# A fused attention, Fourier-mixing and MLP kernel: input loads in another order at the start, and the last tiles' normalisation moved

## Chip, core and metric

One NeuronCore of one Trainium2 chip runs the whole program in one launch. The metric is device time in microseconds (us) of that core, the median of three runs. A profiled execution of the same program gives the trace.

## What is computed

The inputs are q, k and v of shape (4 batches, 8 heads, 576 positions, 64), all float32, and four weight matrices of two MLP blocks. Cut to what matters:

```python
scores = q @ k.T / 8                       # banded: position i sees i-63 .. i
attn   = softmax(scores + mask) @ v        # per head
x      = attn as (4, 576, 512)
u      = x + real(fft(fft(x, axis=1), axis=2))
un     = (u - mean(u)) / sqrt(var(u) + 1e-6)
x1     = u + relu(un @ w_ch1) @ w_ch2      # 512 -> 2048 -> 512
u2     = x1 + token mixing of x1           # 576 -> 256 -> 576
out    = u2 + relu(u2 @ w_ch1') @ w_ch2'   # 512 -> 1536 -> 512
```

## The kernel before

The program is written by hand, engine by engine. Each engine's instructions stand in one list and wait on counting semaphores; there is no scheduler, so the order in the source is the order of execution.

**Attention, in 20 slots.** A tile is up to 128 positions of one batch; a batch has five (128, 128, 128, 128 and 64 rows of queries and keys), so there are 20 tiles, n = 0 to 19, with b, t = divmod(n, 5). In slot n, TensorE (PE) does `scores(n+1)` (line 725), the transpose of the queries of tile n+4 (`transpose_qk(n+4, 0)`, L702), `values(n-1)` (probabilities times v, L749), `transpose_probs(n)` (L736) and the transpose of the keys of tile n+4. VectorE (DVE) adds the mask (`masked(n+1)`, L1194), takes the row maximum (L1200), and divides by the row sum (`normalise(n-1)`, L1209 to L1214). ScalarE (ACT) copies transposed queries and probabilities out of PSUM and computes the exponentials (`probs(n+1)`, L994). The scores and the transposed probabilities share PSUM banks 0 and 1, so `transpose_probs(n)` waits until `masked(n+1)` has read the scores.

**The Fourier transform between them.** When a batch is through, its tiles are folded into even and odd sums (GpSimd, called POOL: `fold_end`, `even`; DVE: `odd`, L1222 and L1224), split into a high and a low part for the matrix products (ACT `eo_high`; DVE `eo_low`, L1233), multiplied along the sequence (`seq`, five units a batch, results split by `y_high` and `y_low`, L1238) and along the channels (`channels`, three parts a batch). These pieces are spread over the slots of the next batches. POOL splits the two tables of the transform (`seq_raw`, `ch_raw`) into high and low parts at L510 and L512; the first `seq` stands in slot 6.

**Loads.** All go through SyncE's (SP's) one queue, in the order of the source. `load_qk(n)` loads queries and keys of tile n (256 KB each for a full tile, in pieces of 64 floats) and waits until tile n-5's have been transposed; `load_v(n)` loads the values of tile n and waits until `values(n-5)` is done.

**The way into the first MLP.** The first block of 384 rows of u is read back from memory while attention still runs (`load_block`, after slot 14's other loads). DVE takes its statistics (`prepare(0, 0, 0)` to `prepare(0, 0, 3)`: `BATCH_NORM_STATS2`, L1259, three times, then aggregate and L1268), ACT its square root (`deviation`, L1008, which needs another function table than the exponential), DVE the reciprocal (`scale`, L1275 to L1283), POOL the three normalised pieces (L600). PE transposes each piece (`flip`, L682), ACT copies the high part (`flip_hi`, L945), DVE subtracts for the low part (`flip_lo`, L1306). Before, all three transposes use PSUM bank 2, so each waits for `flip_lo` of the one ahead. Then `mlp_products` begins: `hidden(0)`, `output(0)` and so on (L657 to L659), with the last pieces of the transform between them (`last_transform`). `hidden(0)` of the first block waits for all three `flip_lo`; `last_transform(0)` waits for `xs_ready` of all 20 tiles.

## Time and profile before

| what | us |
|---|---|
| median of three runs (lowest, highest) | 958.07 (954.95, 961.29) |
| the profiled execution's own time | 957.75 |
| its span, first to last instruction | 955.9 |
| PE busy in the span | 919.8 (96%) |
| DVE, ACT, POOL busy | 326.9, 231.7, 177.8 |

The span is cut into 40 slices of about 24 us on the page. PE is busy for nine tenths or more in nearly all slices after the seventh; the first seven, the attention, are the ones where it is not. The granted clock of PE is at its higher level almost everywhere. In the timeline, a row gives start, duration, engine, line, operation, output and inputs, and in brackets the idle time ahead of it on its engine with what ended it.

### The profile page before, as it was taken

The page shows a single profiled execution, that of the slowest core. Times are in us where ns is not written, and L with a number is a line of the kernel's source. Part 1 is how long each engine was busy: PE and PEld are TensorE (multiplying, and loading weights), DVE is VectorE, ACT ScalarE, POOL GpSimd, SP SyncE. Part 2 cuts the span into 40 slices and gives each one's busy share as a digit, 9 for nine tenths or more (in the row PEclk, how much of TensorE's full clock was granted, in tenths as well). Part 3 has the DMA queues.
Part 4 walks back from the last instruction along what each step waited for, and adds up shares of the span by engine and source line. Part 5 has one row for each costly group of instructions (what it writes and reads, how often), then busy time and mean ns, then how long its engine had stood idle before and what let it go on. Part 6 is the DMA issues. An engine that isn't in the chain of part 4 may idle for free.

```text
span 955.9 us, 14503 instructions
## 1 busy us (share of the span) xinstructions
PE 919.8 (96%) x5778; PEld 823.5 (86%) x5778; DVE 326.9 (34%) x587; ACT 231.7 (24%) x536; POOL 177.8 (19%) x195
## 2 busy tenths in 40 slices
PE   7689997999999999999999999999999999999997
PEld 6578876989998998989999998879899999998996
DVE  5578795336222222222222222551222222221211
ACT  4577773223111111111111111211111111111110
POOL 0345667756000000000000594000000000000000
PEclk9899997999999999999999999999999999999999
DMA  9998636041100100100101544861010101010000
GB/s 203 225 206 194 167 91 203 29 165 56 67 1 1 67 1 1 67 1 23 44 1 49 173 128 153 261 216 34 1 67 1 66 0 66 0 66 1 34 1 34
DMA packets 113357, 75.49 MB, mean 79 GB/s; under 512 B 75856, under 2 KB 90896, under 8 KB 113300
## 3 DMA queue, kind: packets, MB, share of 16 engines
q1 hardware_dynamic: 112660, 72.59, 27.4%
q0 software_dynamic: 640, 2.10, 0.6%
q8 instruction: 42, 0.69, 0.3%
q14 instruction: 15, 0.12, 0.0%
HBM read 55.78 MB, written 18.88 MB: 78 GB/s over the span
## 4 chain that ended last, share of the span: by engine, by line
PE 88%; DVE 3%; DMA 3%; SPq 3%; issue 2%; ACT 1%; POOL 0%; DVEq 0%; ACTq 0%
PE ps L657 27%; PE ps L659 26%; PE ps L658 26%; PE ps L749 2%; PE ps L682 2%; PE ps L702 2%; PE ps L725 2%; PE ps L736 1%; SPq L359 1%; DMA yd<-x_out 1%; DMA u_out<-yd 1%; SPq L349 1%; PE ps L665 1%; DMA k_in<-in_k 1%; DMA ubE<-u_out 1%
## 5 line engine op out<-in xcount | busy, mean ns | idle before, releaser
L1391 DVE SCALAR_TENSOR_TENSOR hl<-ps,hh 128x384 fp32r<-128x384 f32 x168 | 93.7, 557 | 428.1 <-ACT hh L1110 428.1
L657 PE MATMUL ps<-unh,w1h 128*128 128x384 f32 x672 | 229.3, 341 | 1.5 <-DVE unl L1306 1.4
L659 PE MATMUL ps<-unh,w1l 128*128 128x384 f32 x672 | 226.3, 337 | 0.0
L658 PE MATMUL ps<-unl,w1h 128*128 128x384 f32 x672 | 225.7, 336 | 0.0
L1110 ACT ACTIVATE hh<-ps 128x384 fp32r<-128x384 f32 x168 | 82.7, 492 | 518.2 <-PE ps L659 518.2
L659 PE MATMUL ps<-w2h,hl 128*128 128x512 f32 x504 | 199.3, 395 | 0.0
L658 PE MATMUL ps<-w2l,hh 128*128 128x512 f32 x504 | 198.9, 395 | 0.0
L657 PE MATMUL ps<-w2h,hh 128*128 128x512 f32 x504 | 195.9, 389 | 0.0
L657 PEld LDWEIGHTS ps<-unh,w1h 128*128 128x128 f32 x672 | 126.3, 188 | 8.1 <-issue 1.9
L658 PEld LDWEIGHTS ps<-unl,w1h 128*128 128x128 f32 x672 | 126.3, 188 | 5.0
L659 PEld LDWEIGHTS ps<-unh,w1l 128*128 128x128 f32 x672 | 126.1, 188 | 0.0
L659 PEld LDWEIGHTS ps<-w2h,hl 128*128 128x128 f32 x504 | 94.5, 188 | 20.1
L658 PEld LDWEIGHTS ps<-w2l,hh 128*128 128x128 f32 x504 | 94.5, 188 | 16.3
L657 PEld LDWEIGHTS ps<-w2h,hh 128*128 128x128 f32 x504 | 94.7, 188 | 15.4
L510 POOL CAST w1h<-w_raw 128x512 fp32r<-128x512 f32 x28 | 18.1, 646 | 292.5 <-DMA w_raw<-in_moe_w_ch 292.4
L994 ACT ACTIVATE sc<-sc,smax 128x128 f32<-128x128 f32 (+1 forms) x160 | 49.0, 399 | 0.9 <-DVE smax L1200 0.8
L1306 DVE TENSOR_TENSOR unl<-ps,unh 128x512 fp32r<-128x512 f32 x36 | 24.9, 691 | 61.1 <-ACT unh L945 61.1
L945 ACT CAST unh<-ps 128x512 fp32r<-128x512 f32 x36 | 21.1, 586 | 71.0 <-PE ps L682 71.0
L512 POOL TENSOR_TENSOR w1l<-w_raw,w1h 128x512 fp32r<-128x512 f32 x28 | 37.3, 1333 | 2.3
L1194 DVE TENSOR_TENSOR sc<-ps,mask 128x1024 f32<-128x1024 f32 (+1 forms) x20 | 24.4, 1218 | 10.7 <-PE ps L725 10.7
L1003 ACT COPY pT<-ps 128x512 f32<-128x512 f32 (+1 forms) x40 | 20.0, 548 | 29.8 <-PE ps L736 29.8
L736 PE MATMUL ps<-ident,sc 128*128 128x128 f32 (+1 forms) x160 | 21.5, 281 | 5.7 <-issue 5.7
(126 smaller groups left out, 905.1 us busy)
## 6 DMA issues: line engine op xcount, KB each, us to landing
w_raw<-in_moe_w_ch SPq DMA_DIRECT2D x56, 256.0 KB, 4.0
v_in<-in_v SPq DMA_DIRECT2D x28, 256.0 KB, 4.7
xt<-x_out SPq DMA_DIRECT2D x20, 256.0 KB, 3.5
ub<-u_mid SPq DMA_DIRECT2D x6, 768.0 KB, 4.6
x_out<-ub SPq DMA_DIRECT2D x6, 768.0 KB, 3.6
q_in<-in_q SPq DMA_DIRECT2D x16, 256.0 KB, 4.8
k_in<-in_k SPq DMA_DIRECT2D x16, 256.0 KB, 5.5
yd<-x_out SPq DMA_DIRECT2D x16, 256.0 KB, 3.7
```

The source lines that it names most:

```text
L512: pool.tensor_tensor(lo, raw, hi.bitcast(F32), ALU.subtract).then_inc(done, 1)
L657: mm(out_, lhs[0], rhs[0], start=first, stop=False)
L658: mm(out_, lhs[0], rhs[1], start=False, stop=False)
L659: return mm(out_, lhs[1], rhs[0], start=False, stop=last)
L736: last = nc.tensor.transpose(ps[:, half, P * g:P * g + rows], sc[0:rows, n % 2, 4 * half + g, :], ident[0:rows, 0:rows])
L945: act.copy(unh[slot][:, :, P * s_:P * s_ + P], ps[:, bank, :].rearrange("p (a b) -> p a b", b=P))\
L994: last = act.activation(sc[0:rows, n % 2, g, :], sc[0:rows, n % 2, g, :], ACT.Exp, bias=smax[0:rows, n % 4, g:g + 1])
L1003: act.copy(pT[:, n % 2, 4 * half:4 * half + 4, 0:rows], ps[:, half, :].rearrange("p (g b) -> p g b", b=P)[:, :, 0:rows]).then_inc(pT_copie ...
L1110: act.activation(hh_[:, j % 2, :], ps[:, j % 2, 0:BLK], ACT.Relu).then_inc(m["h_hi"], 1)
L1194: tt(sc[0:rows, i, :, :], ps[0:rows, 0:2, :].rearrange("p a (g b) -> p (a g) b", b=P), m_, ALU.add)\
L1306: tt(unl[slot][:, :, P * s_:P * s_ + P], ps[:, bank, :].rearrange("p (a b) -> p a b", b=P), unh[slot][:, :, P * s_:P * s_ + P].bitcast(F32 ...
L1391: nc.vector.scalar_tensor_tensor(hl_[:, j % 2, :], ps[:, j % 2, 0:BLK], 0.0, hh_[:, j % 2, :].bitcast(F32), ALU.max, ALU.subtract)\
```

## The change

1. The first loads stand in another order in SP's list. Queries and keys of tile n+4 now stand ahead of the values of tile n; the sequence table stands behind the queries and keys of tile 7 and the values of tile 3; the values of tile 4 stand in slot 0 behind the queries and keys of tile 8, and the mirror indices and the channel table in slot 1 behind those of tile 9.
2. `eo_low(0, 2)` on DVE moves from slot 4 to slot 5, behind `odd(0, 0)`.
3. The statistics of the first MLP block move one slot earlier on DVE (slots 15 and 16 in place of 16 and 17); the square root on ACT moves to slot 16, with a small exponential behind it.
4. The three normalised pieces are computed on DVE (`normal`, the tensor_scalar that later blocks use, L1290 before) in place of POOL: two in slot 18, one after `normalise(18)`.
5. In the last slot PE does `channels(2, 0)` first, then two transposes of normalised pieces back to back into banks 2 and 7, then the last probabilities; the third transpose waits for the first low part alone. ACT and DVE follow in that order, and `y_high(2, 4)` stands ahead of `probs(19)`.

```diff
+            load_qk(4)
             load_v(0)
-            load_qk(4)
+            load_qk(5)
             load_v(1)
-            load_qk(5)
+            load_qk(6)
             load_v(2)
+            load_qk(7)
+            load_v(3)
             sp.dma_start(seq_raw[:, :, :, :], dft_seq_d).then_inc(seq_in, 16)
-            load_qk(6)
-            load_v(3)
-            load_qk(7)
-            load_v(4)
-            sp.dma_start(mirror[:, :, :], mirror_d).then_inc(mirror_set, 16)
-            sp.dma_start(ch_raw[:, :, :], dft_ch_d).then_inc(ch_in, 16)
             for n in range(TILES):
...
+                if n == 0:
+                    load_v(4)
+                if n == 1:
+                    sp.dma_start(mirror[:, :, :], mirror_d).then_inc(mirror_set, 16)
+                    sp.dma_start(ch_raw[:, :, :], dft_ch_d).then_inc(ch_in, 16)
...
-                if n == TILES - 1:
-                    for s_ in range(SUB):
-                        if s_ == 0:
-                            pool.wait_ge(mC["ln"], 2 * SUB + 5)
-                        if s_ == 2:
-                            pool.wait_ge(mC["unT_ready"], 1)
-                        pool.tensor_scalar(un[:, s_ % 2, :], ub[0][:, s_, :], st[:, s_, 6:7], st[:, s_, 10:11],
-                                           ALU.subtract, ALU.mult).then_inc(mC["un_ready"], 1)
...
                 if n == TILES - 1:
-                    flip(mC, 0, 0, 1, bank=2)
+                    channels(LAST - 1, 0)
+                    flip(mC, 0, 0, 0, bank=2, banks=2)
+                    flip(mC, 0, 0, 1, bank=7, banks=2)
...
-                if n == TILES - 2:
-                    flip(mC, 0, 0, 0, bank=2)
-            channels(LAST - 1, 0)
-            flip(mC, 0, 0, 2, bank=2)
+            flip(mC, 0, 0, 2, bank=2, banks=2)
             values(TILES - 1)
...
+                if n == TILES - 2:
+                    y_high(b - 1, 4)
                 probs(n + 1)
-                if n == TILES - 3:
-                    deviation(0, 0)
...
+                if n == TILES - 4:
+                    deviation(0, 0)
+                    act.activation(st[:, 0, 12:13], mask[:, 0, 0:1], ACT.Exp)
...
-                    eo_low(b, 2)
-                if n == TILES - 4:
+                    if b >= 1:
+                        eo_low(b, 2)
+                if n == TILES - 5:
                     prepare(0, 0, 0)
                     prepare(0, 0, 1)
-                if n == TILES - 3:
+                if n == TILES - 4:
                     prepare(0, 0, 2)
                     prepare(0, 0, 3)
                 if n == TILES - 2:
-                    prepare(0, 0, 5)
+                    scale(0, 0)
+                    normal(0, 0, 0)
+                    normal(0, 0, 1)
```

SP's list at the start, before, from the queries of tile 3 on (`v_in_69` and `v_in_63` hold the values of tile 0, `v_in_70` and `v_in_64` those of tile 1; the 64-row loads are tile 4):

```order
9 L349 DMA q_in<-in_q 128x8x64
10 L349 DMA k_in<-in_k 128x8x64
11 L359 DMA v_in_69<-in_v 1x8x64
12 L359 DMA v_in_69<-in_v 64x8x64
13 L359 DMA v_in_63<-in_v 128x8x64
14 L349 DMA q_in<-in_q 64x8x64
15 L349 DMA k_in<-in_k 64x8x64
16 L359 DMA v_in_70<-in_v 128x8x64
17 L359 DMA v_in_64<-in_v 128x8x64
18 L349 DMA q_in<-in_q 128x8x64
```

The same stretch of SP's list in the changed kernel:

```order
9 L349 DMA q_in<-in_q 128x8x64
10 L349 DMA k_in<-in_k 128x8x64
11 L349 DMA q_in<-in_q 64x8x64
12 L349 DMA k_in<-in_k 64x8x64
13 L359 DMA v_in_69<-in_v 1x8x64
14 L359 DMA v_in_69<-in_v 64x8x64
15 L359 DMA v_in_63<-in_v 128x8x64
16 L349 DMA q_in<-in_q 128x8x64
17 L349 DMA k_in<-in_k 128x8x64
18 L359 DMA v_in_70<-in_v 128x8x64
```

Queries and keys of tile 4 moved ahead of tile 0's values, and those of tile 5 ahead of tile 1's.

DVE's list in slot 18, before, from `y_low(2, 3)` to the second `flip_lo` (`st` are the statistics, `yl` the low part of a sequence unit, `unl_105` the low part of the transposed pieces):

```order
167 L1238 TENSOR_TENSOR yl<-ps,yh 128x322
168 L1275 RECIPROCAL st<-st 128x3
169 L1277 TENSOR_TENSOR st<-st 128x3
170 L1279 TENSOR_TENSOR st<-st 128x3
171 L1281 TENSOR_SCALAR st<-st 128x3
172 L1283 TENSOR_TENSOR st<-st 128x3
173 L1238 TENSOR_TENSOR yl<-ps,yh 1x322
174 L1209 TENSOR_SCALAR rsum<-ps 128x8
175 L1211 RECIPROCAL rsum<-rsum 128x8
176 L1214 TENSOR_TENSOR xs_3_84<-ps,rsum 128x2x4x64
177 L1306 TENSOR_TENSOR unl_105<-ps,unh_103 128x4x128 x2
```

The same stretch in the changed kernel, from the last of the five small instructions of `scale` on:

```order
172 L1279 TENSOR_TENSOR st<-st 128x3
173 L1286 TENSOR_SCALAR un<-ub_107,st 128x512 x2
174 L1234 TENSOR_TENSOR yl<-ps,yh 1x322
175 L1205 TENSOR_SCALAR rsum<-ps 128x8
176 L1207 RECIPROCAL rsum<-rsum 128x8
177 L1210 TENSOR_TENSOR xs_3_84<-ps,rsum 128x2x4x64
178 L1286 TENSOR_SCALAR un<-ub_107,st 128x512
179 L1302 TENSOR_TENSOR unl_105<-ps,unh_103 128x4x128 x2
```

Two of the `un` pieces now stand ahead of the last `y_low`, and the third ahead of the low parts.

PE's list in the last slot of the changed kernel, from the last unit of `channels(2, 0)` to the first product of `values(19)`:

```order
566 L651 MATMUL ps<-chh,yh 128x258
567 L652 MATMUL ps<-chl,yh 128x258
568 L653 MATMUL ps<-chh,yl 128x258
569 L676 MATMUL ps<-ident,un 128x128 x8
570 L730 MATMUL ps<-ident,sc 128x128 x8
571 L676 MATMUL ps<-ident,un 128x128 x4
572 L743 MATMUL ps<-v_in_68,pT 64x65
```

Before, four of these eight transposes of `un` stood ahead of `values(18)`, four behind it, and the channels behind the transposed probabilities.

## Rows read from the trace of the kernel before

**Rows 1.** The page's head line.

```profile
span 955.9 us, 14503 instructions
```

**Rows 2.** The waits, one row: who waited for whom, total us, times, longest.

```profile
PE ps L702 <- DMA k_in<-in_k: 8.6, 5, 2.4
```

**Rows 3.** Timeline of PE, slots 0 to 5: query transposes and scores.

```profile
17.85 0.43 PE L702 MATMUL ps<-ident,q_in 64*128 64x64 f32 x4 [0.98 <-DMA k_in<-in_k]
...
22.62 0.63 PE L702 MATMUL ps<-ident,q_in 128*128 128x128 f32 x4 [1.34 <-DMA k_in<-in_k]
...
29.39 0.63 PE L702 MATMUL ps<-ident,q_in 128*128 128x128 f32 x4 [2.01 <-DMA k_in<-in_k]
...
35.41 0.63 PE L702 MATMUL ps<-ident,q_in 128*128 128x128 f32 x4 [1.85 <-DMA k_in<-in_k]
...
38.80 1.10 PE L725 MATMUL ps<-kT,qT 64*64 64x128 f32 x32 [0.50 <-issue]
42.27 1.09 PE L702 MATMUL ps<-ident,q_in 128*128 128x128 f32 x4 [2.37 <-DMA k_in<-in_k]
...
48.03 1.30 PE L725 MATMUL ps<-kT,qT 64*64 64x128 f32 x32
```

**Rows 4.** Windows: stretch, busy us by engine, then PEclk, DMA share, GB/s.

```profile
40.00:44.00 4.00, 1.73 (x17) 1.43 (x19) 2.40 (x2) 1.52 (x5) 0.00 (x0) 0.71 1.35 213
44.00:48.00 4.00, 4.00 (x36) 3.53 (x35) 1.06 (x3) 1.36 (x3) 1.37 (x2) 0.50 1.05 192
...
142.00:146.00 4.00, 0.31 (x2) 0.32 (x3) 1.43 (x8) 3.77 (x10) 2.44 (x2) 0.76 1.00 291
...
150.00:154.00 4.00, 3.34 (x16) 3.37 (x17) 2.08 (x4) 1.68 (x3) 3.21 (x5) 0.50 0.78 192
```

**Rows 5.** Timeline: POOL's split of the sequence table, DVE in slot 5.

```profile
27.27 0.72 POOL L510 CAST seqh<-seq_raw 128x644 fp32r<-128x644 f32 x1 [26.83 <-DMA seq_raw<-in_dft_seq]
...
32.66 1.55 POOL L512 TENSOR_TENSOR seql<-seq_raw,seqh 128x644 fp32r<-128x644 f32 x1
...
50.70 0.69 DVE L1233 TENSOR_TENSOR eol_end<-eo_end,eoh_end 65x514 fp32r<-65x514 f32 x1 [0.87 <-ACT eoh_end L1018]
51.32 1.21 DVE L1194 TENSOR_TENSOR sc<-ps,mask 128x1024 f32<-128x1024 f32 x1
```

**Rows 6.** Timeline of DVE: the mask of slot 16, the statistics in slots 16 and 17.

```profile
124.72 1.21 DVE L1194 TENSOR_TENSOR sc<-ps,mask 65x1024 f32<-65x1024 f32 x1
...
130.03 1.28 DVE L1259 BATCH_NORM_STATS2 st<-ub 128x6 f32<-128x512 f32 x2
...
137.28 1.09 DVE L1268 TENSOR_SCALAR st<-st 128x3 f32<-128x3 f32 x1
```

**Rows 7.** Timeline of the last slot, up to the MLP's first product.

```profile
142.09 0.48 DVE L1238 TENSOR_TENSOR yl<-ps,yh 128x322 fp32r<-128x322 f32 x1
...
143.29 0.17 DVE L1283 TENSOR_TENSOR st<-st 128x3 f32<-128x3 f32 x1
143.56 6.19 POOL L600 TENSOR_SCALAR un<-ub,st 128x512 f32<-128x512 f32 x3 [5.22 <-DVE st L1283]
...
145.69 1.12 PE L682 MATMUL ps<-ident,un 128*128 128x128 f32 x4 [3.70 <-POOL un L600]
...
146.74 2.00 PE L749 MATMUL ps<-v_in,pT 128*64 128x65 f32 x32
...
150.66 1.09 PE L682 MATMUL ps<-ident,un 128*128 128x128 f32 x4 [1.92 <-DVE unl L1306]
...
156.38 1.15 PE L749 MATMUL ps<-v_in,pT 128*64 128x65 f32 x32
...
158.92 0.41 PE L657 MATMUL ps<-unh,w1h 128*128 128x384 f32 x1 [1.39 <-DVE unl L1306]
```

**Rows 8.** Prices on DVE: a group (busy us, mean ns) and one line (ns min/median/max).

```profile
L1290 DVE TENSOR_SCALAR un<-ub,st 128x512 f32<-128x512 f32 x15 | 8.0, 538 | 0.0
...
L1224 DVE TENSOR_TENSOR eo<-eo x8: 424/1379/1393, 49.4 to 160.6; 128x255 f32<-128x255 f32 x8
```

More of the change, by code:

```diff
@@ L1060, in _ @@
                     y_high(b - 1, 0)
+                if n == TILES - 4:
+                    deviation(0, 0)
+                    act.activation(st[:, 0, 12:13], mask[:, 0, 0:1], ACT.Exp)
                 if t == 2 and b >= 1:
                     y_high(b - 1, 2)
-                if t == 3 and b >= 1:
+                if t == 3 and 1 <= b < LAST:
                     y_high(b - 1, 4)
@@ L1069, in _ @@
             flip_hi(act, mC, 0, 0, 0, bank=2)
-            flip_hi(act, mC, 0, 0, 1, bank=2)
+            flip_hi(act, mC, 0, 0, 1, bank=7)
             copy_probs(TILES - 1)
+            flip_hi(act, mC, 0, 0, 2, bank=2)
             z_sine(LAST - 1, 0)
             eo_high(LAST, 2)
-            flip_hi(act, mC, 0, 0, 2, bank=2)
             eo_high(LAST, 1)
@@ L1339, in _ @@
                     odd(b - 1, 0)
+                    if b == 1:
+                        eo_low(0, 2)
                 if t == 2 and b >= 1:
@@ L1353, in _ @@
                 if n == TILES - 2:
-                    prepare(0, 0, 5)
+                    scale(0, 0)
+                    normal(0, 0, 0)
+                    normal(0, 0, 1)
             y_low(LAST - 1, 4)
             normalise(TILES - 2)
+            normal(0, 0, 2)
             flip_lo(mC, 0, 0, 0, bank=2)
-            flip_lo(mC, 0, 0, 1, bank=2)
+            flip_lo(mC, 0, 0, 1, bank=7)
             odd(LAST, 1)
+            flip_lo(mC, 0, 0, 2, bank=2)
+            combine(LAST - 1, 0)
             eo_low(LAST, 2)
-            combine(LAST - 1, 0)
-            flip_lo(mC, 0, 0, 2, bank=2)
             normalise(TILES - 1)
```

## The prediction

> **What bounds the kernel now.** I start from the page's head line: a span of 955.9 us [rows 1]; the profiled execution itself took 957.75, so 1.85 us lie around the span. PE is busy for 96% of it, and what it lacks lies in the attention, the first 159 us. The change touches nothing behind that, so the question is how much earlier the first product of the MLP, at 158.92 [rows 7], starts. The waits come next: PE waits five times, 8.6 us in total, for loaded keys [rows 2]. PE's timeline shows where: ahead of the query transposes of tiles 4 to 8, 0.98, 1.34, 2.01, 1.85 and 2.37 us [rows 3]. One such slot, from transpose to next scores, takes 35.41 to 38.80, 3.39 us; the next one, with work of the same kind, takes 42.27 to 48.03, 5.76 us [rows 3]. The windows say why: the granted clock is 0.71 in 40 to 44 us and 0.50 in 44 to 48 [rows 4], the lower of the two levels (1.2 against 2.4 GHz), after the idle 2.37 us. So that fall cost 2.4 us. The timeline of the last slot, read last, shows the second hole: PE waits 3.70 us for POOL's first normalised piece, 1.92 for a low part, 1.39 for the last one, and does much of the rest at the lower level (32 products of values in 2.00 us, where the next 32 take 1.15) [rows 7]; the clock is 0.76 in 142 to 146 and still 0.50 in 150 to 154 [rows 4].
>
> **The loads.** A full tile of queries and keys is 512 KB, one of values 386, 512, 256, 512 and 510 KB, the sequence table 966, the channel table with the mirror indices 775; these come from the shapes. Between the arrivals that PE waited for, 22.62 minus 17.85 = 4.77 us for 1024 KB of small pieces (tile 1's values, tile 5's queries and keys), and 35.41 minus 29.39 = 6.02 us for another 1024 KB [rows 3]: 215 and 170 KB a us; I take 190. From 22.62 to 29.39 came 768 KB of small pieces (4.0 us) and the sequence table, so the table took 2.7; from 35.41 to 42.27 came 1022 KB of them (5.4 us) and the channel table, so that took 1.5. Now subtract what no longer stands ahead of each. Tile 4's arrival loses 386 KB: 15.8. Tile 5's loses 512 KB: 19.9. Tile 6's loses tile 2's values and the sequence table, 1.4 + 2.7: 25.3. Tile 7's loses 512 KB and that table, 2.7 + 2.7: 30.0. Tile 8's loses tile 4's values and the channel table, 2.7 + 1.5: 38.1.
>
> PE's slots against these: in slots 0 to 3 the chain of mask, exponential, transpose and copy is then the bound, at some 4.2 to 4.7 us a slot (a slot of before less its wait: 26.3 to 32.5 less 2.0), so scores stand at about 19.5, 24.2, 28.5 and, after 0.5 us of waiting for tile 7, 33.4. Scores take 1.1 us, PE is idle from 34.5 to 38.1, longer than the 2.37 us behind which the clock fell before. I take it to fall again: slot 4 runs its 5.76 us, and the gain at scores(6) is 42.27 minus 38.1 = **4.2 us**. If it holds, the slot takes 3.39 and the gain is 6.6. The bounds: with 170 KB a us the later loads gain less idle time back but every removed KB is worth more, 4.6; with 215, 3.7. Values arrive later than before for tiles 0, 1, 2 and 4, by up to 512 KB (2.7 us), but values(n-1) is wanted one slot behind queries and keys n+4: tile 3's arrive before tile 8's queries. That costs nothing.
>
> From slot 5 on DVE counts. Taking `eo_low(0, 2)` out of slot 4's list frees its 0.87 us wait and 0.69 us ahead of the mask at 51.32 [rows 5], on which the transposed probabilities hang: up to 1.6 gained, less the 0.7 that it costs one slot later. Against it stands POOL: it split the sequence table from 27.27 to 34.2 [rows 5]; the table now lands behind tile 3's values, at about 35, and the splits run to 42, so POOL's fold of batch 0 lies beside DVE's `odd(0, 1)`. The line L1224 takes 0.42 us alone and 1.39 otherwise [rows 8]. I take +0.3 gained for the three together, between -0.8 and +0.9. **Start: 4.5 us**, own bounds 3 to 7.5. After slot 6 the loads run ahead (tile 11's queries are due about 51 and wanted at 59), so nothing takes it back.
>
> **Slots 15 to 18.** Two statistics, 1.28 us [rows 6], now stand ahead of the mask of tile 17, which starts at 124.72 [rows 6] straight behind DVE's folding; the transposed probabilities follow it. That **costs 1.3 us**. Where they stood, and where the aggregate and the 1.09 us of L1268 [rows 6] stood in slot 17, PE was at its sequence products with some slack, so their leaving gives nothing to PE there: 0, at best 0.3. On ACT the square root with its two table changes moves to a place where it waited for PE anyway: 0 while that cover holds; without it the second load would cost about 1 us.
>
> **The last slot**, in the clock of before plus 1.3. DVE: `y_low(2, 3)` starts at 142.09 and `scale` ends at 143.46 [rows 7]: 144.8. Two normalised pieces of 538 ns [rows 8]: 145.9 (on POOL three took 6.19 [rows 7]). The last `y_low`: 146.4. PE: the last unit of channels, 146.8; two transposes at the full level, half of 1.12 [rows 7] each: 147.9; probabilities, no longer than values(19)'s 1.15: 149.0. Meanwhile DVE: `normalise(18)` about 1.2, third piece 0.54, two low parts of 0.7: 149.5. ACT copies the third transpose: 150.3; `odd(3, 1)` 1.1 with 0.7 of the last low part ends at 151.6 at best. POOL folds batch 3 at that moment; I add 0.4 for it: **hidden(0) at 152.0**, 6.9 earlier than 158.92. Then `last_transform(0)` wants `normalise(19)`, which on DVE stands behind the last low part, `combine` and `eo_low`, 2.7 us behind, while hidden(0) takes 2.2: 0.4 lost. **End: 6.5 us**, the 1.3 counted. Bounds: 8.5 if nothing of DVE meets POOL and the third low part is ready with values(19); 4.5 if the third piece and the fold each wait for a whole POOL instruction.
>
> On those meetings: L1224's 424 and 1379 ns [rows 8] differ by what POOL does beside it. The Trainium skill ("SBUF — State Buffer", section "Who interferes with whom") says that a VectorE instruction with two SBUF inputs, or in a two-port mode, and a GpSimd instruction that reads SBUF exclude each other for the whole instruction, and whoever issues first wins. By that rule, the trace agrees; a `normal` that comes second to POOL's fold would wait for all of it, which is the lower bound of the end just given.
>
> **Sum.** 957.75 - 4.5 - 6.5 = 946.75 for the profiled execution; the median of before lies 0.3 above its profile, so 958.07 - 11.0 = **947.0**.
>
> **Rivals.**
> - *The clock holds in slot 4.* For it: no other PE wait is left ahead of it, where before four stood in a row. Against: 3.6 us idle, and in the last slot it fell within 3.7 us of idleness behind full work [rows 4, 7]. Price 2.4 us more, and half a microsecond if DVE meets POOL less: 944.5.
> - *Only the end gains.* The queue serves loads less in order than I assume, or the chain of mask and exponential needs 6 us a slot when loads don't hold it. For it: the rates of 170 and 215 differ by a quarter. The start then gives about 1: 950.5.
> - *DVE gives the end back.* All of normalisation is now on the engine that also masks and folds; if every piece meets POOL, the end gives 2 at most in place of 6.5: 951.5.
> - *The clock stays low*, the case on the slower side. Place: slots 4 to 9. Each slot at the lower level costs 2.4 us (5.76 against 3.39 [rows 3]). The gain of 11 holds one such slot already; from five more on, the kernel is slower; six would give 947 + 14.4 = 961.4. Against it: before, the clock was up again by the slot after. The Trainium skill ("TensorE: Matmul & The Clock Gate", section "HAM oscillation — how this bites in real kernels") warns that short groups of products between waits for loads start at the low rate group after group; by that rule this rival would be right for a kernel that waits in each slot.
> - *The order does nothing*: excluded by the lists of instructions, which do differ as shown.
>
> **How the numbers follow.** The forecast 0.52, the clock holding 0.25, only the end 0.12, DVE gives back 0.08, slow clock 0.03. A measurement of this kernel tells about 1% (9.6 us, that is below 948.5 or above 967.7). The forecast's own range is 944 to 950, some three quarters of it below 948.5: 0.39; the holding clock adds 0.25, the second rival 0.01: faster 0.65, slower 0.02, same 0.33. The range of 8 in 10 takes in the bounds of start and end, 7.5 + 8.5 at one side, and 1 + 4.5 at the other, cut by the little left there: 941 to 952.5.
>
> **What would show it.** Right: query transposes of tiles 4 to 7 with at most half a microsecond of waiting, the one of tile 8 at about 38 behind some 3.5 us of it, granted clock 0.5 in 40 to 44; the mask of tile 17 about 1.3 us later than the gain would have it; three `un` pieces of 0.54 on DVE; PE without a gap over 1 us in the last slot, at clock 1.0; hidden(0) near 147.5. Wrong: waits of PE for values, `odd(0, 1)` or `normal` at 1.4 us or more, a second low clock behind slot 5, or a first PE wait for weights behind hidden(0).

## The result and the profile after

The changed kernel takes 947.95 us in the median of four runs (947.34 to 949.77), the kernel before 959.0 in the four beside it; the ratio is 0.9892, with a 95% interval of 0.9855 to 0.993. The forecast was 947.0, with a range of 941 to 952.5; it took a change of about 1% as the least that a measurement tells. The ratio is a change of 1.1%; the end of its interval nearer to 1 is one of 0.7%. The profiled execution took 949.77 us. Line numbers behind L600 are 4 to 8 lower in the changed kernel: transposes of queries and keys are L696, scores L719, transposed probabilities L730, values L743, the mask L1190, the low parts of the fold L1229.

The head line, to compare with [rows 1]:

```profile
span 948.0 us, 14501 instructions
```

The waits, the row that answers to [rows 2]: five waits for keys have become two.

```profile
PE ps L696 <- DMA k_in<-in_k: 4.1, 2, 3.5
```

PE's timeline in slots 1 to 6, against [rows 3]. A wait of 0.57 for tile 5 is left, none for tiles 4, 6 and 7; then PE waits 3.53 us for tile 8.

```profile
20.98 0.63 PE L696 MATMUL ps<-ident,q_in 128*128 128x128 f32 x4 [0.57 <-DMA k_in<-in_k]
...
33.25 1.10 PE L719 MATMUL ps<-kT,qT 64*64 64x128 f32 x32 [0.50 <-issue]
37.89 1.08 PE L696 MATMUL ps<-ident,q_in 128*128 128x128 f32 x4 [3.53 <-DMA k_in<-in_k]
...
43.06 1.10 PE L719 MATMUL ps<-kT,qT 64*64 64x128 f32 x32 [0.50 <-issue]
...
49.17 1.09 PE L719 MATMUL ps<-kT,qT 64*65 64x128 f32 x16 [0.55 <-issue]
...
53.88 1.07 PE L730 MATMUL ps<-ident,sc 128*128 128x128 f32 x8 [1.94 <-issue]
...
58.06 0.64 PE L651 MATMUL ps<-seqh,eoh 128*128 128x322 f32 x1 [0.78 <-DVE eol L1229]
```

Scores of tile 6, which stood at 48.03 [rows 3], stand at 43.06, 4.97 earlier. The windows show the clock at its lower level twice (columns: stretch, busy us of PE, PEld, DVE, ACT, POOL, then PEclk, DMA share, GB/s):

```profile
40.00:44.00 4.00, 3.50 (x62) 3.09 (x58) 2.46 (x5) 2.22 (x7) 3.92 (x6) 0.84 1.10 285
44.00:48.00 4.00, 2.46 (x52) 2.19 (x44) 3.93 (x4) 2.09 (x8) 1.57 (x2) 1.00 0.68 134
54.00:58.00 4.00, 3.29 (x18) 2.88 (x17) 2.77 (x4) 3.36 (x9) 3.92 (x4) 0.62 1.37 218
58.00:62.00 4.00, 3.94 (x41) 3.09 (x41) 1.76 (x5) 1.60 (x5) 1.76 (x2) 0.53 1.35 223
142.00:146.00 4.00, 3.25 (x27) 2.91 (x26) 3.56 (x10) 2.11 (x7) 1.16 (x3) 1.00 0.96 273
150.00:154.00 4.00, 4.00 (x25) 3.68 (x26) 3.86 (x8) 0.80 (x2) 3.40 (x3) 1.00 0.58 181
```

The fall after the wait for tile 8 is short: in 40 to 44 the clock is 0.84 where [rows 4] had 0.71, and in 44 to 48 it is 1.00 where it was 0.50. A second fall, at 54 to 62 (slots 6 and 7; slot n begins with scores of tile n+1), was not there before: PE's window of 58 to 62 in the kernel before reads

```profile
58.00:62.00 4.00, 2.74 (x19) 1.00 1.28 211
```

(PE's busy time, PEclk, DMA share, GB/s). In the last slot the clock now holds in both windows. POOL's split of the sequence table and DVE in slots 5 and 6, against [rows 5]:

```profile
34.86 0.72 POOL L512 CAST seqh<-seq_raw 128x644 fp32r<-128x644 f32 x1 [34.41 <-DMA seq_raw<-in_dft_seq]
...
40.23 1.55 POOL L514 TENSOR_TENSOR seql<-seq_raw,seqh 128x644 fp32r<-128x644 f32 x1
```

```profile
43.21 1.86 DVE L1218 TENSOR_TENSOR eo<-xs,xs 128x512 f32<-128x512 f32 x1
...
51.42 1.22 DVE L1229 TENSOR_TENSOR eol_end<-eo_end,eoh_end 65x514 fp32r<-65x514 f32 x1
52.57 1.21 DVE L1190 TENSOR_TENSOR sc<-ps,mask 65x1024 f32<-65x1024 f32 x1
```

The table comes 7.6 us later, POOL's fold of batch 0 lies beside DVE's, and DVE's `odd(0, 1)` takes 1.86 us in place of 0.69. The low part takes 1.22 us, in front of a mask. The statistics, against [rows 6]:

```profile
122.67 1.27 DVE L1255 BATCH_NORM_STATS2 st<-ub 128x6 f32<-128x512 f32 x2
123.87 1.20 DVE L1190 TENSOR_TENSOR sc<-ps,mask 65x1024 f32<-65x1024 f32 x1
```

The last slot, against [rows 7]. The transposes no longer wait for POOL, and the longest wait of PE is 0.85 us.

```profile
142.94 1.00 DVE L1286 TENSOR_SCALAR un<-ub,st 128x512 f32<-128x512 f32 x2
...
145.63 1.37 DVE L1286 TENSOR_SCALAR un<-ub,st 128x512 f32<-128x512 f32 x1 [0.26 <-PE ps L676]
```

```profile
144.93 1.09 PE L676 MATMUL ps<-ident,un 128*128 128x128 f32 x8
145.86 1.04 PE L730 MATMUL ps<-ident,sc 128*128 128x128 f32 x8
147.75 0.63 PE L676 MATMUL ps<-ident,un 128*128 128x128 f32 x4 [0.85 <-DVE unl L1302]
148.31 1.15 PE L743 MATMUL ps<-v_in,pT 128*64 128x65 f32 x32
150.00 0.41 PE L651 MATMUL ps<-unh,w1h 128*128 128x384 f32 x1 [0.55 <-DVE unl L1302]
```

And the prices, against [rows 8]: the normalised piece is 586 ns in the mean of 18, drawn up by the third one's 1.37 us.

```profile
L1286 DVE TENSOR_SCALAR un<-ub,st 128x512 f32<-128x512 f32 x18 | 10.4, 586 | 0.3 <-PE ps L676 0.3
```

**The account in four marks.** The starts of scores and of the first MLP product, read off PE's timeline of each kernel, give a ledger (us). Here s(n) is the start of the scores of tile n and h that of hidden(0); "s(8) to s(17)" and its like are the time between two marks, the other columns are points in time. Left out is s(18) to s(19), which is 5.53 to 5.55 in every row:

| profiled execution | s(6) | s(8) | s(8) to s(17) | s(17) to s(18) | s(19) to h | h | span |
|---|---|---|---|---|---|---|---|
| before | 48.03 | 62.41 | 61.10 | 6.97 | 22.90 | 158.92 | 955.9 |
| changed | 43.06 | 59.17 | 62.29 | 8.16 | 14.85 | 150.00 | 948.0 |
| changed, again | 41.71 | 57.16 | 62.64 | 8.15 | 14.86 | 148.36 | 946.1 |
| e1 loads only | 42.55 | 58.90 | 62.57 | 6.98 | 22.73 | 156.72 | 954.3 |
| e2 end only | 48.63 | 63.02 | 61.10 | 8.17 | 14.86 | 152.69 | 950.3 |
| e3 filling | 41.23 | 56.89 | 62.65 | 8.16 | 14.87 | 148.11 | 946.1 |
| e4b statistics later | 41.55 | 57.59 | 61.10 | 6.98 | 15.76 | 146.97 | 944.7 |
| e5 low part in slot 4 | 41.78 | 58.63 | 61.09 | 8.18 | 14.86 | 148.30 | 946.7 |
| e6 pieces on POOL | 41.61 | 57.39 | 62.60 | 8.17 | 16.13 | 149.83 | 947.7 |
| e7 one bank | 40.63 | 56.66 | 62.28 | 8.14 | 17.38 | 150.00 | 947.8 |
| e8 filling, low part behind | 40.89 | 55.29 | 61.12 | 8.15 | 14.86 | 144.96 | 942.8 |
| e9 all | 40.77 | 54.95 | 61.10 | 6.95 | 15.76 | 144.31 | 942.2 |
| e10 low part behind | 42.93 | 56.76 | 61.09 | 8.15 | 14.87 | 146.41 | 944.8 |
| e11 tile 8 behind | 38.31 | 55.76 | 62.60 | 8.17 | 14.87 | 146.94 | 944.6 |

Changed against before, profile against profile: 4.97 gained up to s(6), 1.73 lost to s(8), 1.19 lost to s(17), 1.19 lost for the statistics, 8.05 gained in the last slot; hidden(0) is 8.92 earlier. The second execution of the same changed kernel has it 10.56 earlier, with everything from s(17) to hidden(0) alike within 0.02.

### The profile page after: what moved, and what is told of

Read it like the earlier page. It is cut to its first block, busy times and chain, and to the rows that moved or that the text cites. A ratio compares the mean times of both kernels' runs of the same rounds, so it can differ in the third digit from the quotient of the medians.

```text
span 948.0 us, 14501 instructions
## 1 busy us (share of the span) xinstructions
PE 918.2 (97%) x5778; PEld 821.5 (87%) x5778; DVE 330.4 (35%) x590; ACT 231.6 (24%) x537; POOL 172.5 (18%) x192
## 4 chain that ended last, share of the span: by engine, by line
PE 88%; SPq 4%; DMA 3%; DVE 2%; issue 2%; ACT 0%; DVEq 0%; ACTq 0%
PE ps L651 27%; PE ps L653 27%; PE ps L652 27%; PE ps L743 2%; PE ps L719 2%; SPq L349 2%; PE ps L676 2%; PE ps L730 1%; PE ps L696 1%; DMA yd<-x_out 1%; SPq L359 1%; DMA k_in<-in_k 1%; DMA u_out<-yd 1%; DMA ubE<-u_out 1%; DVE xdl L948 1%
## 5 line engine op out<-in xcount | busy, mean ns | idle before, releaser
L1190 DVE TENSOR_TENSOR sc<-ps,mask 128x1024 f32<-128x1024 f32 (+1 forms) x20 | 24.4, 1218 | 11.3 <-PE ps L719 11.3
L730 PE MATMUL ps<-ident,sc 128*128 128x128 f32 (+1 forms) x160 | 20.0, 268 | 7.7 <-issue 7.7
```

The costliest lines, as they stand in the source:

```text
L730: last = nc.tensor.transpose(ps[:, half, P * g:P * g + rows], sc[0:rows, n % 2, 4 * half + g, :], ident[0:rows, 0:rows])
L1190: tt(sc[0:rows, i, :, :], ps[0:rows, 0:2, :].rearrange("p a (g b) -> p (a g) b", b=P), m_, ALU.add)\
```

## The experiments

Theory A at this point: the two falls of the clock, the one in slot 4 and the one from 54 us on (which the expectations place in slot 7), eat part of what the loads give. Theory B: it is DVE's low part and its meetings with POOL. The ratios below are against the kernel before, run beside each; 0.001 is 1 us, and intervals are some 0.002 to 0.003 to either side. The trace's ledger is the finer measure, but each row of it is a single execution.

**e1, loads only.** The kernel before with the new load list.

```diff
+            load_qk(4)
             load_v(0)
-            load_qk(4)
+            load_qk(5)
             load_v(1)
...
+                if n == 0:
+                    load_v(4)
+                if n == 1:
+                    sp.dma_start(mirror[:, :, :], mirror_d).then_inc(mirror_set, 16)
+                    sp.dma_start(ch_raw[:, :, :], dft_ch_d).then_inc(ch_in, 16)
```

> The kernel before with the new order of loads alone; slots 15 to 19 and the place of the low part of batch 0 as before. Theory A (start and end are separate gains, about 2.0 us of the start being left from tile 8 on, and 6.9 minus 1.2 in the slots behind): 956 to 957 us, that is 1.5 to 3 us under the kernel before. If the fall of the clock in slot 7 comes from DVE's low part in slot 5, it is not there in this kernel, since that part is again in slot 4, and 4 to 5 us are kept: 953.5 to 955. Rival (the loads do nothing for the end, because the sequence chain of the later batches absorbs an earlier start): 958.5 to 959.5. Scores of tile 6 at 43 to 44.5 by every theory but the last. Values of tile 2 on may be late: then PE waits for them by more than 0.5 us.

Measured: 955.15 us, ratio 0.9962 (0.9946 to 0.9978), 3.6 us under before by the ratio and a little more than theory A had. hidden(0) comes 2.20 earlier. The clock falls here too, and behind slot 4 it does so twice (0.69 in 48 to 52, 0.61 in 60 to 64), though the low part stands in slot 4 again: so that part in slot 5 is not needed for a later fall. PE waits for no values.

```profile
36.00:40.00 4.00, 3.21 (x37) 0.50 1.23 190
...
48.00:52.00 4.00, 3.45 (x28) 0.69 1.34 224
```

**e2, end only.** The changed kernel with the load list of before and the low part in slot 4.

```diff
...
-                if n == 1:
-                    sp.dma_start(mirror[:, :, :], mirror_d).then_inc(mirror_set, 16)
-                    sp.dma_start(ch_raw[:, :, :], dft_ch_d).then_inc(ch_in, 16)
...
-                    if b >= 1:
-                        eo_low(b, 2)
+                    eo_low(b, 2)
```

> The changed kernel with the order of loads of before, and the low part of batch 0 in slot 4 again; the new slots 15 to 19 are kept. If the parts are separate: the last slot gives 6.9, and 1.2 of statistics goes off: 5.7 to 6.9 us under the kernel before, 952 to 953.5 us. hidden(0) near 152.0 to 153.2. Rival (the end's gain hangs on the earlier start, because the arrival of tile 8 shifts which POOL instruction DVE's pieces meet): under 4 us, 955 or more.

Measured: 952.27 us, ratio 0.9936 (0.9913 to 0.996): 6.1 us, and hidden(0) at 152.69, 6.23 earlier. The end stands by itself. The two parts' ratios, 0.0038 and 0.0064, add to 0.0102, the change's own is 0.0108: separate gains, as far as the ratios tell. At hidden(0) they add to 8.43, against 8.92 and 10.56 in two executions of the change.

**c1, the changed kernel again**, as a partner for the next three.

> The changed kernel once more, unchanged, so that the three below are compared with it on one chip: 947.3 to 949 us, 0.987 to 0.991 of the kernel before. Scores of tile 9 near 59.2 if the second fall of the clock belongs to it in every execution; near 57.5 if it is an accident of the profiled one.

Measured: 947.15 us, ratio 0.9885 (0.9866 to 0.9904). What the expectation calls tile 9 is tile 8 (59.17 in the first profile); here it is at 57.16. Behind slot 4 the low level is in other places, at the start of slot 6 and again in slot 7:

```profile
48.00:52.00 4.00, 3.94 (x52) 0.62 1.22 232
...
56.00:60.00 4.00, 3.48 (x49) 0.73 1.32 225
```

So a later fall is there in both executions, but its place and price (s(6) to s(17) 78.09 against 78.40, before 75.48) are not the program's alone.

**e3, filling.** PE's wait for tile 8 is filled with products nobody reads (256 columns each, not 512 as the expectation says).

```diff
+                if n == 4:
+                    keep_busy(24)
```

> The changed kernel with 24 products of 512 columns whose result nobody reads, on PE in slot 4 ahead of the transposes of the queries of tile 8: they fill the 3.5 us in which it waits for them. Theory A (the fall of the clock in slot 4 costs 2.4 us, and the next one in slot 7 is a matter of its own): scores of tile 8 unchanged, scores of tile 6 at 40.7 to 41.5 in place of 43.06; the fall in slot 7 may eat half of it: 1.2 to 2.4 us under the changed kernel, 945.5 to 946.8. Theory B (the slots 5 to 7 are bound by DVE and the exchange with POOL, not by PE's clock): tile 8's scores at about 59 either way and the time unchanged, 947.5 to 948.5. If the 24 products outlast the wait, it is slower by what they overrun, under 1.5 us.

Measured: 947.31 us, ratio 0.9878 (0.9854 to 0.9902). The 24 products last 3.13 us, the queries come without a wait, and the first fall is gone:

```profile
34.40 3.13 PE L659 MATMUL ps<-warm 128*128 128x256 f32 x24
37.56 0.63 PE L696 MATMUL ps<-ident,q_in 128*128 128x128 f32 x4
```

```profile
36.00:40.00 4.00, 3.98 (x56) 1.00 0.94 169
...
56.00:60.00 4.00, 3.75 (x45) 0.65 1.21 219
```

The same filling stands in e8 and e9, and in none of the three does the clock fall in slot 4; without it it fell there in seven of eight executions whose loads stand in this order and whose PE list of slot 4 is the changed kernel's (e7 is the eighth). That shows that the idle time made the first fall. Filling brings 1.8 us at s(6) against the first profile and 0.5 against the second, and a later fall follows all the same. At the median it is 1 us or less, under what the expectation wanted; filling alone is no cure.

**e4b, statistics later.** Slots 16 and 17 again, the last slot as changed. The small exponential behind the square root reads `ident` in place of `mask`, as the mask's memory is filled with weights by then.

```diff
-                if n == TILES - 4:
+                if n == TILES - 3:
                     deviation(0, 0)
...
-                if n == TILES - 5:
+                if n == TILES - 4:
                     prepare(0, 0, 0)
...
```

> The changed kernel with the four statistics of the last slots one tile later again (in slots 16 and 17) and the deviation behind them; the last slot as changed. Theory (two statistics of 1.28 us ahead of the mask of tile 17 hold the transposed probabilities, and with them the end, by 1.2 us): 0.8 to 1.2 us under the changed kernel. Rival (the aggregate and the square root with its table loads now meet the masks and exponentials of tiles 18 and 19, which have less slack): the same price is paid one slot later, within 0.5 us of the changed kernel.

Measured: 946.11 us, ratio 0.9869 (0.9848 to 0.989), 1.04 under c1: by the time alone, the theory. The ledger says otherwise. s(17) to s(18) is indeed 1.17 shorter (6.98 against 8.15), but s(19) to hidden(0) is 0.90 longer: the values of the last slot now wait for `xs`, behind the statistics. e9 has the same edit and the same 15.76, and the row reads

```profile
135.43 1.15 PE L743 MATMUL ps<-v_in,pT 128*64 128x65 f32 x32 [0.95 <-DVE xs L1212]
```

Net, the edit is worth 0.27 us; the other 1.1 at hidden(0) comes from ahead of s(17), where this execution's clock did not fall in slot 7. Here the marks bear the rival out, and the median overstated the gain.

**e5, low part in slot 4.**

```diff
-                    if b == 1:
-                        eo_low(0, 2)
...
-                    if b >= 1:
-                        eo_low(b, 2)
+                    eo_low(b, 2)
```

> The changed kernel with the low part of batch 0's end in slot 4 again. In the changed kernel it stands in slot 5 ahead of the mask of tile 7, is stretched beside POOL from 0.7 to 1.2 us, and PE waits 1.9 us for the transposed probabilities behind it. Theory A (that delay makes the second fall of the clock): scores of tile 9 at 57 to 58 in place of 59.2, 1 to 2 us under the changed kernel. Rival (POOL's fold of batch 0 comes late, since the sequence table arrives later: in slot 4 the low part would wait for it for over 1 us ahead of the mask of tile 6, and PE idles there instead): the clock falls one slot earlier or as before, and the time is 0 to 2 us over the changed kernel.

Measured: 948.3 us, ratio 0.9897 (0.9878 to 0.9916), 1.15 over c1. In slot 4 the low part stands, stretched by POOL, ahead of the mask of tile 6 without a wait of its own, and PE waits longer one slot earlier:

```profile
44.69 1.21 DVE L1229 TENSOR_TENSOR eol_end<-eo_end,eoh_end 65x514 fp32r<-65x514 f32 x1
45.82 1.21 DVE L1190 TENSOR_TENSOR sc<-ps,mask 128x1024 f32<-128x1024 f32 x1
```

```profile
47.13 1.94 PE L730 MATMUL ps<-ident,sc 128*128 128x128 f32 x8 [2.69 <-issue]
```

The clock falls one slot earlier too (0.50 in 48 to 52) and stays up behind it, as the rival allowed. The rival's size is right; its mechanism (a wait for the fold) is not what the row shows. By the medians, moving the part to slot 5 was worth about 1 us. The ledger doesn't show it: hidden(0) is at 148.30 here and at 148.36 in c1, as the lower level came once behind slot 4 here and twice there. So the worth of this move stays open, between nothing and 1 us.

**e8, filling, and the low part behind mask and maximum of tile 7.**

```diff
+                if n == 4:
+                    keep_busy(24)
...
                 maximum(n + 1)
+                if n == TILES // 4 + 1:
+                    eo_low(0, 2)
...
-                    if b == 1:
-                        eo_low(0, 2)
```

> The changed kernel with the 24 filling products in slot 4 (they have 256 columns each) and the low part of batch 0 behind the mask and maximum of tile 7 in place of ahead of them. With the filling alone PE still waited 1.38 us for transposed probabilities at 52.08 and 1.66 us for a low part at 56.26, and the clock fell in 56 to 60. Theory A (the low part on the path of the mask is that first wait, and the fall follows from the two together): scores of tile 9 at 55.2 to 56.2 in place of 56.89, no fall or a short one, 0.7 to 2 us under the filling alone, 945 to 946.5. Rival (the wait only moves: PE waits for the low part at the sequence products in place of the probabilities, and falls there): within 0.5 us of the filling alone.

Measured: 944.64 us, ratio 0.9864 (0.9844 to 0.9884), 2.5 under c1. s(8) is at 55.29, the clock 1.00 in every window from 36 to 68, and the waits left are short. The first:

```profile
53.11 0.39 PE L651 MATMUL ps<-seqh,eoh_end 65*128 65x322 f32 x1 [0.96 <-DVE eol_end L1231]
```

From s(6) to s(17) it takes 75.52 us, as before the change (75.48); the whole gain of the loads is kept. It is also steadier: mean clocks of its four runs are 0.997 to 0.999, of c1's 0.992 to 0.997. So neither theory alone gives the loss behind slot 4: with the filling alone (e3) a later fall came all the same, with both edits none did, here and in e9.

**e10, the low part behind, without filling.**

> The changed kernel with the low part of batch 0 behind the mask and maximum of tile 7, without the filling products, so that PE idles about 3 us ahead of tile 8's queries. Theory A (each idle stretch costs by itself): the fall in slot 4 stays, the wait of slot 6 goes, 0.8 to 1.5 us under the changed kernel, 946 to 946.5. Theory B (after the fall in slot 4 the clock is decided by how densely PE works for some slots, so the low part matters only with the clock already up): within 0.5 us of the changed kernel, a second fall in 48 to 60 as before.

Measured: 946.31 us (945.07 to 948.57), ratio 0.9886 (0.9867 to 0.9905). The profiled execution has the wait of 3.53 and the fall in slot 4, and no later one, s(6) to s(17) 74.92: that speaks for theory A, and the time is within what it expected. The ratio does not: it is c1's. The mean clocks of its six runs lie between 0.992 and 0.997, the profiled one's being 0.997, so other executions most likely did fall again. The low part matters, but filling is what makes it dependable. Inconclusive for the low part alone.

**e6, pieces on POOL.** The three normalised pieces on POOL as before, all else changed.

```diff
+                        pool.tensor_scalar(un[:, s_ % 2, :], ub[0][:, s_, :], st[:, s_, 6:7], st[:, s_, 10:11],
+                                           ALU.subtract, ALU.mult).then_inc(mC["un_ready"], 1)
...
-                    normal(0, 0, 0)
-                    normal(0, 0, 1)
...
-            normal(0, 0, 2)
```

> The changed kernel with the three normalised pieces on POOL again, everything else as changed. POOL needs about 2.06 us a piece in the kernel before and cannot start one before DVE's scale, which ends 1.8 us before the flips of the changed kernel start. Theory (the engine of the pieces is most of what the end gained): the first two pieces are there some 4.1 us behind the scale in place of 1.0, PE waits 2.5 to 3.5 us ahead of the first flip, the clock may fall again: 3 to 6 us over the changed kernel, 950 to 953. Rival (the new order on PE, with the last channels, both flips and the probabilities behind one another, carries the end; POOL's pieces are hidden by it and DVE is 1.5 us freer): within 1 us of the changed kernel.

Measured: 949.54 us, ratio 0.9918 (0.9901 to 0.9935). s(19) to hidden(0) is 16.13, only 1.27 more. `scale` ended earlier, POOL's first piece was there when the channels ended, and only the second and third were waited for:

```profile
142.87 0.66 PE L684 MATMUL ps<-ident,un 128*128 128x128 f32 x4
144.93 0.66 PE L684 MATMUL ps<-ident,un 128*128 128x128 f32 x4 [1.41 <-POOL un L602]
...
146.99 0.66 PE L684 MATMUL ps<-ident,un 128*128 128x128 f32 x4 [0.53 <-POOL un L602]
```

The engine of the pieces is a small part of the end; between 1.3 (trace) and some 3 us (ratio), which lies between what the theory and the rival expected.

**e7, one bank.** All three transposes in bank 2.

```diff
-                    flip(mC, 0, 0, 0, bank=2, banks=2)
-                    flip(mC, 0, 0, 1, bank=7, banks=2)
+                    flip(mC, 0, 0, 0, bank=2)
+                    flip(mC, 0, 0, 1, bank=2)
...
```

> The changed kernel with all three flips in one PSUM bank. Theory: the second flip waits until ACT and DVE have copied out the first, and DVE's low part of it stands behind the third normalised piece, so PE waits ahead of the second flip until about 146.0 in the profiled execution of the changed kernel, by some 1.5 to 2 us, and the probabilities, the third flip and the first MLP product move by as much: 1.5 to 2.5 us over the changed kernel, 949 to 950. Rival (the first MLP product is held by the third low part behind DVE's odd fold, and a second flip one microsecond later is hidden by it): within 0.7 us.

Measured: 950.31 us, ratio 0.9926 (0.991 to 0.9942). s(19) to hidden(0) 17.38, 2.52 more, behind a wait of 2.14:

```profile
145.21 1.09 PE L676 MATMUL ps<-ident,un 128*128 128x128 f32 x4 [2.14 <-DVE unl L1302]
```

By the trace the second bank is worth twice the engine of the pieces. The two together are 3.8 of the 8.05 us by which s(19) to hidden(0) grew shorter, and 0.9 came from the statistics (e4b); the rest, the new order on PE and the lower level that is gone from the last slot, was not taken apart. This profile holds a further thing: its start is the changed kernel's, PE waited 2.44 us for tile 8, and the clock stayed up there; a later fall came all the same.

```profile
36.00:40.00 4.00, 3.04 (x48) 1.00 1.35 198
...
56.00:60.00 4.00, 4.00 (x57) 0.59 1.35 222
```

**e9, all that gained**: e8 and the statistics later.

> The changed kernel with what two experiments gained: the 24 filling products in slot 4 and the low part of batch 0 behind the mask and maximum of tile 7 (2.5 us together), and the statistics one tile later (1.0 us). If the two gains are separate, as the clock in 36 to 68 us and the mask of tile 17 have nothing in common: 943.3 to 944.0 us, 0.984 to 0.986 of the kernel before. If an earlier start only finds later stages waiting: 944.6 or more.

Measured: 944.6 us (943.15 to 946.28), ratio 0.9867 (0.9847 to 0.9887): no better than e8. hidden(0) is 0.65 earlier than in e8, 0.3 of it the statistics. By the ratios it beats the changed kernel by about 2 us, as e8 does.

**e11, tile 8 behind.** No filling; in slot 4 the queries of tile 8 are transposed behind values and probabilities, with the low part as in e10.

```diff
-                if n + 4 < TILES:
+                if n + 4 < TILES and n != 4:
                     transpose_qk(n + 4, 0)
...
                 transpose_probs(n)
+                if n == 4:
+                    transpose_qk(n + 4, 0)
```

> The changed kernel with the low part of batch 0 behind the mask and maximum of tile 7, no filling products, and in slot 4 alone the transposes of tile 8's queries behind values and transposed probabilities on PE (and their copy behind the copied probabilities on ACT): tile 8 is wanted by scores two slots later, so nothing of slot 4 needs it. Theory (the 3.5 us in which PE waited for tile 8 were there only because everything else of the slot stood queued behind that one transpose; values and probabilities fit into them, and the clock then has no reason to fall): the transposed probabilities of tile 4 start at 35.7 to 36.5, the queries of tile 8 at 37.9 behind a wait of 1 to 1.5 us, scores of tile 6 at 39.3 to 40.2 in place of 43.06, of tile 8 at 53.5 to 54.5 in place of 59.17, clock 1.00 from 36 on: 0.983 to 0.986 of the kernel before, 2.5 to 4 us under the changed kernel. Rival (two waits of a microsecond each still let the clock fall, or DVE beside POOL's late fold is the bound from slot 4 on): scores of tile 6 at 41 or later, 0.987 to 0.989.

Measured: 946.07 us (943.1 to 946.91), ratio 0.9859 (0.9832 to 0.9886), inside what the theory expected by the ratio, but not by its path:

```profile
37.31 0.63 PE L696 MATMUL ps<-ident,q_in 128*128 128x128 f32 x4 [0.81 <-DMA k_in<-in_k]
...
38.31 1.10 PE L719 MATMUL ps<-kT,qT 64*64 64x128 f32 x32
42.99 0.66 PE L696 MATMUL ps<-ident,q_in 64*128 64x64 f32 x4 [3.58 <-DMA k_in<-in_k]
```

The wait in slot 4 is 0.81 in place of 3.53 and s(6) is at 38.31, even better than expected. Then PE waits 3.58 us for the loads of tile 9, which are there at 42.99. SP issued the queries of tile 9 at 35.84 here and at 36.11 in the first profile of the changed kernel, so slot 4's order on PE did not move them. The wait moved on by a tile, the clock fell in 44 to 48 (0.72) and again in 56 to 60 (0.57), and s(8) is at 55.76, 0.47 behind e8. By the ratio it is as good as e8 without a filling product. What holds the start here is when the loads arrive, not PE's order in one slot.

## Why the prediction was right, and where it was not

- **What bounds it.** Held. The five waits and the end's hole were where time was; e1 and e2 separate the two.
- **The loads.** Tile 8's queries were forecast for 38.1 and came at 37.89 (36.6 to 37.9 over the other executions). The idle stretch was forecast from 34.5 to 38.1 and ran from 34.4 to 37.9. The rates read from the old waits carried over to tile 8, less so to tile 5, whose queries were transposed at 20.98 behind a wait of 0.57 where 19.9 had been forecast. For tile 7 a wait of 0.5 was forecast; there was none in the first profile, 0.36 in e7's. The bounds of this term, 4.6 at 170 KB a us and 3.7 at 215, don't come out of its rows: with the channel table's time worked out at the same rates, 170 gives 3.9 and 215 gives 4.5. That values arriving later cost nothing held.
- **Slot 4.** The clock was forecast to stay down through the slot, 5.76 us long; it took 43.06 minus 37.89, 5.17 us, and in e7 it did not fall. 4.97 us were gained at s(6) in the first profile, 6.3 to 7.4 in the other four with this start (c1, e4b, e6, e7), against 4.2 forecast with bounds of 3.7 and 4.6: this part was sized too low.
- **From slot 5 on: the step that missed.** The text took 0.3 us gained for the low part and POOL's later fold, and said that nothing behind slot 6 takes the start back. The traces show 1.7 us lost by s(8) and 1.2 more by s(17), with a second stretch at the lower level in these slots, which the prediction had listed as a sign of being wrong. `odd(0, 1)` at 1.86 us was on that list too. At s(17) the start was worth 2.05 in the first profile, 3.52 in e6, 3.71 in c1, 4.57 in e7 and 4.82 in e4b, all with one and the same start, against the 4.5 forecast: right for a good execution, too much for a bad one. With the filling and the low part moved behind, it reaches 7.1 (e8, 123.51 minus 116.41) and 7.5 (e9), the upper bound of the start.
- **The low part.** Its price ahead of a mask was taken as 0.7 in slot 5 and up to 1.6, the wait counted, in slot 4. In slot 5 of the changed kernel and in slot 4 of e5 it was 1.2, stretched, without a wait. The move gained about 1 us by the medians and nothing at hidden(0) (e5); standing behind the mask and maximum would have gained more together with the filling (e8), and by itself it is not settled (e10).
- **Statistics.** The cost ahead of the mask of tile 17 was 1.19 against 1.3. Their leaving was said to give PE nothing in the last slots, at best 0.3; it gave 0.90 (e4b, e9). The two nearly cancel: moving them one slot earlier cost 0.3 us.
- **The last slot.** In the clock of before plus 1.3, shifted by the 2.17 us by which s(19) came earlier than that (137.32 against 135.15): `scale` was to end at 142.6 (142.9), the two pieces at 143.7 (143.9), the first two transposes at 145.7 (146.0), hidden(0) at 149.8 (150.00). The third piece met POOL and took 1.37, as the low bound had allowed, and was hidden; the 0.4 us for `normalise(19)` did not appear (PE has no wait behind hidden(0) up to 158). The list of terms for DVE adds to 151.3, not to the 151.6 that the sum goes on with, which is a slip of 0.3. Net of the statistics 6.87 against 6.5.
- **The sum.** 11.0 us were forecast. The two sides' medians differ by 11.05, but 8.92 (first profile) and 10.56 (c1) are what hidden(0) shows, and 0.8 to 1.0 of that is lost again behind it against the one profile of before; e1, whose end is that of before, has 0.6 of this too, so most of it is how that one profile fell out. The prediction looked for hidden(0) near 147.5; it came at 150.00 and, in c1, at 148.36. The bounds of start and end, 16.0 together, put the lower edge of the range at 942.1, not at 941. The kernel before itself ran from 953.69 to 962.57 in these runs. So that the two figures meet is partly luck: the end was sized right; in the start, too little was given to the loads and nothing to the loss behind slot 5, and what is left of both is 0.8 us under the forecast on the average of the five profiles that have it; and the median of before stood 0.9 higher beside the change than ahead of it.
- **DVE beside POOL.** One of the three pieces met POOL's fold, 1.37 us against 0.50 for each of the other two. In slots 4 and 5, 0.69 became 1.86 and 1.22, and that had been left at 0.3 us for everything. The Trainium skill ("SBUF — State Buffer", section "Who interferes with whom") has the two engines exclude each other for a whole instruction on the ports that they share. By that rule, the trace agrees: the low part was issued at 51.42 and took 0.53 us too long, and POOL had begun an instruction of 0.79 us at 51.30, of which 0.67 us were left.
- **The clock that stays low** was a rival for five and more slots, at 0.03. One more low stretch came in the first profile, in slots 6 and 7, and two in c1, and the clock was up again behind them. The Trainium skill ("TensorE: Matmul & The Clock Gate", section "HAM oscillation — how this bites in real kernels") warns of groups of products that start low one after another; the trace agrees in kind, but for two or three stretches and not for each slot.

What stays open: why the clock falls in one execution at the start of slot 6, in another at its end or in slot 7, and in e7 not in slot 4. Waits of 1.89 us in e2 and 1.83 before stood in the same part of the program with no fall behind them, while in c1 it fell at 47.6 behind one of 1.35, so the length of the last wait alone does not decide it.

## What to carry to other kernels

Deliver loads in the order in which they are wanted, but then ask at once what the freed engine waits for next: here the wait for five tiles shrank to one longer wait, and a stall of one kind can be exchanged for another at the lower clock. An instruction that is nobody's hurry belongs behind the one that the next engine waits for, and where VectorE works beside GpSimd it should be priced at its stretched length, here 1.2 to 1.9 us in place of 0.7. Where the clock makes executions of one program differ by a few us, compare marks inside the trace: the median gave e4b's edit 1.0 us, the marks 0.3.

## What the runs showed of the hardware

- Five profiled executions whose start is the same list of instructions (the first, c1, e4b, e6, e7): the stretch from s(6) to s(17) took between 77.14 us (e4b) and 78.40 us (the first), with the low level at different places; s(17) itself varied by 2.8 us.
- DVE's five small instructions of `scale` (128x3) took 0.17 us each in e6, where POOL was idle; in the changed kernel two of them took 0.51 and 0.65 beside POOL's fold, so instructions this small are stretched too:

```profile
141.31 0.51 DVE L1273 TENSOR_TENSOR st<-st 128x3 f32<-128x3 f32 x1
141.85 0.65 DVE L1275 TENSOR_TENSOR st<-st 128x3 f32<-128x3 f32 x1
```

- 24 products of 256 columns took 3.13 us, and behind them slot 4, which ran at the lower level in seven of eight profiles without them, ran at the higher in all three with them.
